# One fp32 matmul in place of three matmuls of rounded parts, in an attention, experts and SoLU kernel

## The edit

All products of the experts and of the last stage become one matmul of the unrounded fp32 operands in place of the three. The parts that held rounded values and remainders are gone, with the operations that made them: the remainders on VectorE and GpSimd, the casts on GpSimd and ScalarE. The weights w1, w2, w_in and w_out are read where the load put them, and only sums of blocks are still made. The w_in and w_out loads go out in the middle of the experts, into tiles of their own. The seven PSUM banks of the experts (four for products, three for mixings) become eight, with a place for each product and each mixing, and each waits for the one that had its bank before. The attention is as it was, but for the copies of its output, which no longer make two parts.

The diff, cut to its core:

```diff
         pg.close()
-        p_ps = [ps(pm, f"p_ps{i}", [P, 512]) for i in range(4)]
-        y_ps = [ps(pm, f"y_ps{i}", [P, 512]) for i in range(Y_BANKS)]
...
+        def w1_part(slot, n, kk):
+
+            if n < 3:
+                return raw[:, slot, :].rearrange("p (kk par f c) -> p kk par f c", kk=2, par=2, f=2)[:, kk, min(n, 1), n // 2, :]
+            return ws[slot][:, n - 3, kk, :]
+
+        def p_bank(s, n):
+
+            at = ORDER.index(n)
+            if isinstance(s, int) and s < 2:
+                return m_ps[(SETS * s + at) % 4][:, 0:NB]
+            return m_ps[at][:, 0:NB]
...
                 e, q, slot = g // (FC // 2), g % (FC // 2), g % 2
-                sp.wait_ge(w1_ready, g - 1)
+                at_least(sp, p_done, SETS * (2 * g - 2))
                 sp.dma_start(raw[:, slot, :].rearrange("p (k f) -> p k f", k=KC),
                              w1[e].rearrange("(k p) f -> p k f", p=P)[:, :, 2 * P * q:2 * P * (q + 1)]
                              ).then_inc(w1_loaded[slot], 16)
-                sp.wait_ge(w2_ready, g - 1)
+                at_least(sp, y_done, TILES * (2 * g - 2))
                 sp.dma_start(raw[:, 2 + slot, :].rearrange("p (f n) -> p f n", f=2),
                              w2[e].rearrange("(c p) n -> p c n", p=P)[:, 2 * q:2 * q + 2, :]
...
             def weigh_sums(g, slot):
 
-                lo, hi, sum_ = ws[slot][:, 0], ws[slot][:, 1], ws_sum[slot][:, 0]
+                sum_ = ws[slot]
                 at_least(pool, p_done, SETS * (2 * g - 2))
                 pool.wait_ge(w1_loaded[slot], 8 * (g - slot) + 16)
                 pool.sem_inc(pool_waited, 1)
-                nc.gpsimd.tensor_tensor(sum_[:, 4], part(0, 1, slot), part(1, 1, slot), ALU.add).then_inc(w1_step, 1)
-                nc.gpsimd.tensor_tensor(sum_[:, 6], part(0, 0, slot), part(0, 1, slot), ALU.subtract).then_inc(w1_step, 1)
-                nc.gpsimd.tensor_copy(hi[:, 0:2], raw[:, slot, :].rearrange("p (kk par f c) -> p par kk f c", kk=2, par=2, f=2)
-                                      [:, :, :, 0, :]).then_inc(w1_step, 1)
-                nc.gpsimd.tensor_copy(hi[:, 2], part(1, 1, slot)).then_inc(w1_step, 1)
-                pool.wait_ge(w1_step, W1_STEPS * g + 4)
+                nc.gpsimd.tensor_tensor(sum_[:, 1], part(0, 1, slot), part(1, 1, slot), ALU.add).then_inc(w1_step, 1)
+                nc.gpsimd.tensor_tensor(sum_[:, 3], part(0, 0, slot), part(0, 1, slot), ALU.subtract).then_inc(w1_step, 1)
+                pool.wait_ge(w1_step, 3 * g + 2)
                 pool.sem_inc(pool_waited, 1)
-                nc.gpsimd.tensor_tensor(sum_[:, 5], sum_[:, 4], part(0, 0, slot), ALU.subtract).then_inc(w1_step, 1)
-                nc.gpsimd.tensor_tensor(lo[:, 0:2], raw[:, slot, :].rearrange("p (kk par f c) -> p par kk f c", kk=2, par=2, f=2)
-                                        [:, :, :, 0, :], f32(hi[:, 0:2]), ALU.subtract).then_inc(w1_step, 1)
-                pool.wait_ge(w1_step, W1_STEPS * g + 6)
+                nc.gpsimd.tensor_tensor(sum_[:, 2], sum_[:, 1], part(0, 0, slot), ALU.subtract).then_inc(w1_step, 1)
+                pool.wait_ge(w1_step, 3 * g + 3)
                 pool.sem_inc(pool_waited, 1)
-                nc.gpsimd.tensor_tensor(sum_[:, 3], part(1, 0, slot), sum_[:, 5], ALU.subtract).then_inc(w1_step, 1)
-                nc.gpsimd.tensor_tensor(lo[:, 2], part(1, 1, slot), f32(hi[:, 2]), ALU.subtract).then_inc(w1_step, 1)
...
-            def weigh_parts(g, slot):
-
-                lo, hi, sum_ = ws[slot][:, 0], ws[slot][:, 1], ws_sum[slot][:, 0]
-                pool.wait_ge(w1_step, W1_STEPS * g + 8)
-                pool.sem_inc(pool_waited, 1)
-                nc.gpsimd.tensor_copy(hi[:, 3:5], sum_[:, 3:5])
-                nc.gpsimd.tensor_copy(hi[:, 5:7], sum_[:, 5:7]).then_inc(w1_step, 1)
-                pool.wait_ge(w1_step, W1_STEPS * g + W1_STEPS)
-                pool.sem_inc(pool_waited, 1)
-                nc.gpsimd.tensor_tensor(lo[:, 3:5], sum_[:, 3:5], f32(hi[:, 3:5]), ALU.subtract)
-                nc.gpsimd.tensor_tensor(lo[:, 5:7], sum_[:, 5:7], f32(hi[:, 5:7]), ALU.subtract).then_inc(w1_ready, 1)
-
-            def split_w2(g, slot):
-                rows = raw[:, 2 + slot, :].rearrange("p (f n) -> p f n", f=2)
-                lo, hi = w2s[slot][:, 0], w2s[slot][:, 1]
-                at_least(pool, y_done, TILES * (2 * g - 2))
-                pool.wait_ge(w2_loaded[slot], 8 * (g - slot) + 16)
-                pool.sem_inc(pool_waited, 1)
-                nc.gpsimd.tensor_copy(hi, rows).then_inc(w2_step, 1)
-                pool.wait_ge(w2_step, g + 1)
-                pool.sem_inc(pool_waited, 1)
-                nc.gpsimd.tensor_tensor(lo[:, 0], rows[:, 0], f32(hi[:, 0]), ALU.subtract)
-                nc.gpsimd.tensor_tensor(lo[:, 1], rows[:, 1], f32(hi[:, 1]), ALU.subtract).then_inc(w2_ready, 1)
...
+                nc.gpsimd.tensor_tensor(sum_[:, 0], part(1, 0, slot), sum_[:, 2], ALU.subtract).then_inc(w1_ready, 1)
...
-            def product(s, n, i, g, slot, bt):
-
-                bank = p_bank(i, n)
+            def product_waits(s, n, g):
+
                 if n == 1:
                     pe.wait_ge(w1_ready, g + 1)
+                if isinstance(s, int) and s < 3:
+                    early_bank_free(s, n)
+                    return
+                at = ORDER.index(n)
+                if at < 5:
+                    pe.wait_ge(acc_written, TILES * (s - 2) + at + 2)
+                else:
+                    pe.wait_ge(p_sum, SETS * s + at - 6)
...
+            def product(s, n, i, g, slot, bt):
+
+                product_waits(s, n, g)
+                bank = p_bank(s, n)
                 part = {1: 0, 2: 1, 4: 2, 3: 3, 5: 4, 6: 5, 7: 6}[n]
                 for kk in range(2):
-                    for w, x in ((1, 1), (1, 0), (0, 1)):
-                        mm = nc.tensor.matmul(bank, ws[slot][:, w, part, kk, :], xs[:, 2 * bt + kk, x, part, :],
-                                              start=(kk == 0 and w == 1 and x == 1),
-                                              stop=(kk == 1 and w == 0))
+                    mm = nc.tensor.matmul(bank, w1_part(slot, part, kk), xs[:, 2 * bt + kk, part, :],
+                                          start=(kk == 0), stop=(kk == 1))
                 mm.then_inc(p_done, 1)
...
-            def mix(s, t, slot, ring, g):
+            def mix_waits(s, t, slot, g):
 
                 if t == 0:
-                    pe.wait_ge(w2_ready, g + 1)
-                    pe.wait_ge(h_split, BLOCKS * s + 3)
+                    pe.wait_ge(w2_loaded[slot], 8 * (g - slot) + 16)
+                    pe.wait_ge(hhi_ready, BLOCKS * s + 3)
                 if t == 3:
-                    pe.wait_ge(h_split, BLOCKS * s + BLOCKS)
-                if isinstance(s, int) and s == LAST and t == 5:
-                    pe.wait_ge(x2_raw, 6)
+                    pe.wait_ge(hhi_ready, BLOCKS * s + BLOCKS)
+                mix_bank_free(s, t)
+
+            def mix_bank_free(s, t):
+
+                if isinstance(s, int) and s == 0:
+                    at_least(pe, acc_written, t - 2)
+                elif isinstance(s, int) and s == LAST:
+                    if t == 5:
+                        pe.wait_ge(x2_raw, 6)
+                    else:
+                        pe.wait_ge(acc_written, TILES * LAST + 2 if t == 4 else TILES * (LAST - 1) + t + 3)
+                elif isinstance(s, int) and s == LAST - 1:
+                    pe.wait_ge(p_sum, SETS * LAST + (1, 2, 3, 5, 6, 7)[t])
+                elif t == 0:
+                    at_least(pe, acc_written, TILES * (s - 1) + 1)
+                elif t == 1:
+                    pe.wait_ge(p_kept, s + 2)
                 else:
-                    at_least(pe, acc_written, TILES * s + t + 1 - Y_BANKS + (isinstance(s, int) and s == LAST and t == 4))
+                    pe.wait_ge(p_sum, SETS * s + SETS + (1, 2, 3, 5)[t - 2])
+
+            def mix(s, t, ring, slot, g):
+
+                mix_waits(s, t, slot, g)
                 tok = slice((t % 3) * P, (t % 3 + 1) * P)
                 for f in range(2):
-                    b = 2 * f + t // 3
-                    for h, w in ((1, 1), (1, 0), (0, 1)):
-                        mm = nc.tensor.matmul(mixed_at(s, t), hs[ring][:, h, b, tok], w2s[slot][:, w, f, :],
-                                              start=(f == 0 and h == 1 and w == 1), stop=(f == 1 and h == 0))
+                    mm = nc.tensor.matmul(mixed_at(s, t), hs[ring][:, 2 * f + t // 3, tok],
+                                          raw[:, 2 + slot, f * DM:(f + 1) * DM], start=(f == 0), stop=(f == 1))
                 mm.then_inc(y_done, 1)
...
                 for kk in range(KH):
-                    rows = slice(kk * P, (kk + 1) * P)
-                    x_hi, x_lo = x2[:, q % 2, SETS + part, rows], x2[:, q % 2, part, rows]
-                    nc.tensor.matmul(up_bank(q, n), x_hi, win_hi[:, part, kk], start=(kk == 0), stop=False)
```

(222 more changed lines are left out.)

205 lines of the change are left out of this document (37 added, 168 removed).

## What the kernel has to compute

```python
# attention: softmax of banded scores with a slope per head, then a @ v -> x [1536, 512]
p = domain_probs / (domain_probs.sum(-1, keepdims=True) + 1e-09)
for e in range(4):
    h = np.maximum(x @ w1[e], 0.0)              # w1 [4, 512, 1024]
    out += p[:, e:e + 1] * (h @ w2[e])          # w2 [4, 1024, 512]
h = out @ w_in                                  # w_in [512, 1024]
sm = softmax(h)
solu = h * sm
ln = (solu - mean(solu)) / np.sqrt(var(solu) + 1e-06) * g_ln
return ln @ w_out                               # w_out [1024, 512]
```

## Baseline

| | before |
|---|---|
| median of 3 runs (lowest to highest), us | 736.57 (736.55 to 736.79) |
| span of the profiled execution, first to last instruction, us | 734.9 |
| granted clock of TensorE, mean of the span | 1.000 |
| TensorE matmul busy, us (share) | 731.3 (100%) |
| TensorE weight load busy, us (share) | 650.4 (89%) |
| VectorE busy, us (share) | 511.4 (70%) |
| ScalarE busy, us (share) | 223.9 (30%) |
| GpSimd busy, us (share) | 350.9 (48%) |

### Profiler output for the unedited kernel

One profiled execution on the slowest core, in us unless ns is written; L12 is line 12 of the kernel. 1 busy time (PEld: TensorE's weight loads), 2 busy tenths in 40 slices (PEclk: granted clock), 3 DMA queues, 4 the chain that ended last, 5 costly groups with the idle time before them and its releaser, 6 DMA issues.

```text
span 734.9 us, 12604 instructions
## 1 busy us (share of the span) xinstructions
PE 731.3 (100%) x3992; PEld 650.4 (89%) x3992; DVE 511.4 (70%) x1029; ACT 223.9 (30%) x421; POOL 350.9 (48%) x395
## 2 busy tenths in 40 slices
PE   9999999999999999999999999999999999999998
PEld 7888899889998899988899988999888888888887
DVE  5777768766676765767767667676677758767772
ACT  5667742111111111111111211111114466433332
POOL 4558546436253362524526255261529986432400
PEclk9999999999999999999999999999999999999999
DMA  8835300100010000100001000000033000000001
GB/s 225 246 107 149 107 31 1 58 30 30 29 58 29 29 29 29 57 29 29 29 29 48 37 29 29 29 29 0 0 115 115 0 1 12 18 30 29 15 29 44
DMA packets 38228, 36.12 MB, mean 49 GB/s; under 512 B 14513, under 2 KB 31153, under 8 KB 38193
## 3 DMA queue, kind: packets, MB, share of 16 engines
q1 hardware_dynamic: 36448, 33.46, 14.4%
q10 hardware_dynamic: 1744, 2.23, 0.9%
HBM read 32.54 MB, written 3.15 MB: 49 GB/s over the span
## 4 chain that ended last, share of the span: by engine, by line
PE 100%; ACT 0%; issue 0%
PE y_ps L895 35%; PE p_ps L875 32%; PE o_ps L942 5%; PE pT_ps L923 3%; PE s_ps L913 3%; PE out_ps L1153 3%; PE out_ps L1151 3%; PE out_ps L1152 3%; PE up_ps L1123 3%; PE up_ps L1121 3%; PE up_ps L1122 3%; PE lnT_ps L1136 1%; PE xt_ps L953 1%; PE xr_ps L1036 1%; PE o_ps L1012 1%; PE out_ps L895 0%
## 5 line engine op out<-in xcount | busy, mean ns | idle before, releaser
L895 PE MATMUL y_ps<-w2s,hs 128*128 128x512 f32 x1140 | 265.3, 390 | 0.0
L895 PEld LDWEIGHTS y_ps<-w2s,hs 128*128 128x128 f32 x1140 | 213.4, 188 | 43.4 <-issue 0.3
L875 PE MATMUL p_ps<-xs,ws 128*128 128x384 f32 x1344 | 240.1, 335 | 0.0
L875 PEld LDWEIGHTS p_ps<-xs,ws 128*128 128x128 f32 x1344 | 234.5, 188 | 2.6
L1620 DVE SCALAR_TENSOR_TENSOR acc<-y_ps,pr,acc 128x512 f32<-128x512 f32 x178 | 133.0, 749 | 66.6 <-PE y_ps L895 62.4
L1233 ACT ACTIVATE hs<-hs_sum 128x384 fp32r<-128x384 f32 x128 | 67.2, 525 | 147.8 <-DVE hs_sum L1585 81.8
L1604 DVE SCALAR_TENSOR_TENSOR hs<-hs_sum,hs 128x384 fp32r<-128x384 f32 x128 | 93.4, 730 | 19.7 <-ACT hs L1233 19.5
L681 POOL CAST w2s<-raw_sum 128x1024 fp32r<-128x1024 f32 x16 | 16.6, 1039 | 172.5 <-PE y_ps L895 172.5
L1228 ACT ACTIVATE kept<-p_ps 128x384 f32<-128x384 f32 x32 | 15.8, 492 | 232.3 <-PE p_ps L875 232.3
L1246 ACT ACTIVATE neg_s<-neg_s,row 128x256 f32<-128x256 f32 (+1 forms) x96 | 42.0, 482 | 26.9 <-DVE row L1642 26.7
L1571 DVE TENSOR_TENSOR hs_sum<-p_ps,kept 128x384 f32<-128x384 f32 x32 | 17.9, 558 | 42.8 <-PE p_ps L875 42.5
(11 more groups left out here) (213 smaller groups left out, 1014.5 us busy)
## 6 DMA issues: line engine op xcount, KB each, us to landing
raw_sum<-in_w SPq DMA_DIRECT2D x28, 512.0 KB, 3.3
qk<-in_qkW SPq DMA_DIRECT2D x16, 256.0 KB, 3.4
qk<-in_qkW SPq DMA_DIRECT2D x31, 128.0 KB, 3.4
v_sb<-in_v SPq DMA_DIRECT2D x16, 192.0 KB, 3.2
out<-o_sb SPq DMA_DIRECT2D x11, 256.0 KB, 2.0
raw_sum<-in_w ACTq DMA_DIRECT2D x4, 512.0 KB, 5.9
raw_sum<-in_w_in SPq DMA_DIRECT2D x1, 2048.0 KB, 7.7
wout_lo_a_sum<-in_w_out SPq DMA_DIRECT2D x1, 1792.0 KB, 7.4
```

What stands on the lines that cost most here:

```text
L875: mm = nc.tensor.matmul(bank, ws[slot][:, w, part, kk, :], xs[:, 2 * bt + kk, x, part, :], start=(kk == 0 and w == 1 and x == 1), stop=(kk ...
L895: mm = nc.tensor.matmul(mixed_at(s, t), hs[ring][:, h, b, tok], w2s[slot][:, w, f, :], start=(f == 0 and h == 1 and w == 1), stop=(f == 1 ...
```

## On the chip

The kernel now needs 20.8% more time.

The changed kernel takes 890.12 us (889.77 to 890.45) against 736.68 us (736.55 to 737.17): ratio of the runs 1.2079, 95% interval 1.2062 to 1.2096, so it is 153.4 us slower. The span goes from 734.9 to 888.0 us, by 153.1.

The account below looks back on a forecast made before the run. TensorE was taken to bound the kernel for 100% of the span. Products 65 us, mixings 77, last stage 34 and its halves 1.5 made 178 us more; less 3 us at the ends, 911 us, range 888 to 925.

Parts of the forecast that it names:

- Slower, because TensorE bounds the kernel: Whole kernel: TensorE is the chain that ended last for 100% of the span; chance of a slower kernel 0.87.
- Two instructions for a call, each with two streams: Each fp32 matmul: two instructions streaming their columns twice, four streams and two fixed parts in place of three and three.
- The strongest rival: All changed matmuls: each fp32 instruction streams its columns once, saving about 209 us, ending near 528 us; faster 0.12.
- The other engines' savings and the eight banks: Outside TensorE: VectorE loses 93.4 us of remainders, only 3 us taken off at the ends; eight banks win nothing.
- the sum: TensorE's added time: 448 products 65 us, 384 mixings 77, last stage 34 and 1.5; together 178 us.
- the cost of a call: Experts' matmuls: a product goes from 536 to 682 ns, +146; a mixing from 698 to 898, +200.
- the fixed part: Each TensorE instruction: some 16 ns beside its stream, taken from rounded matmuls and given to fp32 ones too.
- The paces of before: Rounded matmuls before the change: 178.6 ns each in the product, 232.7 ns each in the mixing.
- The slope from these paces: Rounded matmuls between 384 and 512 columns: 0.423 ns a column, taken as one stream at 2.4 GHz.

## Looking back

### Why the prediction was right, and where its sum was off

The forecast was 911 us, range 888 to 925; measured were 890.1. The main cause of the 153.4 us: an fp32 matmul is two TensorE instructions that each take two cycles a column, so four streams of the columns in place of the three of the rounded matmuls, on an engine that was already the whole critical path. With the matmuls alone replaced, and every bank, wait, tile and split of the old kernel kept, it took 890.2 us against 890.1 for the whole change.

- Slower, because TensorE bounds the kernel: right. TensorE was busy for 100% of the span before and after, at a granted clock of 1.0 (2.4 GHz) in both.
- Two instructions for a call, each with two streams: right in what it costs. It had been read from calls against records of the attention's fp32 matmuls, and from the duration of an fp32 instruction of 256 columns, 397 ns against 283 rounded. The pace after confirms it on the full array: 322.6 ns for 384 columns and 429.2 for 512, 0.834 ns a column where the rounded ones have 0.42.
- The strongest rival, one stream for each instruction and 528 us: wrong. Its evidence was the scores' pace of 143 ns for 256 columns. In the trace before, 80 of the 137 steps from one such score instruction to the next are 6 or 7 ns: two of different halves of the rows run side by side. The next pair then most often starts 216 ns after the first (40 of the other 57 steps are 209 to 212 ns), and 215.8 ns is the pace of the fp32 instructions of 256 columns on the full array after the change. So the trace before, read from start to start, already spoke against this rival.
- The other engines' savings and the eight banks worth nothing beyond some 3 us at the ends: right, and not even the 3 us came. VectorE lost 96.8 us of work, GpSimd 244.5 and ScalarE 28.8; the span holds 3.6 us beside TensorE's busy time before and after, and the run that kept all that work and the seven banks took the same 890.2 us.
- The size: the sum had 178 us, less those 3 us, against 153.4. The mis-sized term is the cost of a call: 146 ns more for a product of 384 columns and 200 for a mixing of 512, where the paces give 122.6 (two of 322.6 in place of three of 174.2) and 174.4 (two of 429.2 in place of three of 228.0). The step that failed is the fixed part, the time of an instruction beside its stream: 16 ns were taken from the rounded instructions and given to each fp32 one, which has 2.5. That is 27 ns too much a call, a little more than the whole miss. With all products fp32, cutting each mixing matmul into two halves, 768 instructions more, added 1.6 us, where 16 ns each would have added 12.
- Two smaller errors nearly cancelled, by luck. The paces of before were busy time over count, 178.6 and 232.7 ns, about 4.5 ns too high, since the busy time of a block holds the drain of its last instruction, which overlaps the next block (a block of 42 products is busy for 7.47 us, and the next begins after 7.30). That made the three old matmuls 13 to 14 ns too dear. The slope from these paces, 0.423 instead of 0.417 ns a column, made the four streams 10 to 13 ns too dear.
- The number of streams is not all: four rounded matmuls in each mixing in place of three took 824.2 us, 20.9 us more than the 803.3 with one fp32 matmul there, at the same four streams. Each rounded instruction pays about 14 ns beside its stream. So three rounded matmuls of 512 columns (684 ns) stand against one of fp32 (858 ns) as 0.80, not as three to four.

### What to carry to other kernels

Where TensorE is the whole chain, price a change of number format by streams of columns (the columns times the cycles that each takes) first and by the fixed cost of each instruction second, and take both from instructions of that very format in the trace. Taking work off engines that TensorE does not wait for bought nothing here, 370 us of it on three engines. Read a pace from start to start within one block of like instructions; busy time over count is too long by the drain of each block (178.6 against 174.2 ns), too short for the pace of one instruction where two run side by side (the scores, 143 ns), and the busy times of groups that take turns can't be added.

### What the runs showed of the hardware that was not expected

A rounded matmul has 13 to 15 ns beside its stream at each of three widths (119.9 ns at 256 columns, 174.2 at 384, 228.0 at 512), an fp32 instruction only 2.5 (215.8, 322.6, 429.2, with two cycles a column). Why the rounded ones pay this was not tried. Two rounded matmuls in a row with the same stationary operand were no faster than with a new one (a mixing's median is 227 ns in each place of the three), but each has a weight load of its own in the trace, also where the operand stays. The weight load alone does not explain it in a simple way: its records last 188 ns in the rounded kernel and 190 in the fp32 one, and the fp32 values of 65 columns, with a weight load each, go by every 112 ns in the median, less than the streams of 384 and 512 columns (160.0 and 213.3 ns). So the cause of these 13 to 15 ns stays open.
